# Later low parts on GpSimd in a fused attention and two-layer kernel: one GELU remainder moved behind a slot's other work, seven weight remainders each one slot or more later

## What was changed

It has two parts. In each of the seven halves that have attention beside them, the low part of tile 4 (slot 5) was made between the product of `diagonal_of` 1 and that of `diagonal_of` 2; it is now made behind all GpSimd work of the slot: the product of `diagonal_of` 2 and the multiplication of `k_T` at level 3. In the first half alone, the piece of `w_out` that stood in slot 1 is gone from there, and the pieces behind it move up: piece 8 from slot 1 to 7, piece 9 from slot 7 to 10, and pieces 10 to 15 from slots 10 to 15 to slots 11 to 16. ScalarE's high parts of these pieces move with them.

```
-    by_pool = {0: rows_left[0:1], 1: rows_left[1:2], 7: rows_left[2:3]}
-    by_pool |= {10 + i: rows_left[3 + i:4 + i] for i in range(6)}
+    by_pool = {0: rows_left[0:1], 7: rows_left[1:2]} | {10 + i: rows_left[2 + i:3 + i] for i in range(7)}
...
-    LOW_LAST = (4, 7, 8, 9, 10)
-
-    LOW_BETWEEN = 5
+    LOW_LAST = (4, 5, 7, 8, 9, 10)
...
             def both(n, b, a, n1):
                 for slot in range(SLOTS):
-                    if 1 <= slot <= FT and slot not in LOW_LAST and slot != LOW_BETWEEN:
+                    if 1 <= slot <= FT and slot not in LOW_LAST:
                         gelu_low(n, slot - 1)
                     for s in plan[slot]:
                         step(*s, n1, a, b)
-                        if s == ("diagonal_of", 1):
-                            gelu_low(n, LOW_BETWEEN - 1)
                     if slot in LOW_LAST:
                         gelu_low(n, slot - 1)
                     for i in slot_pieces(n, slot):
                         weight_piece(i)
```

## The computation

```
for t in range(S):
    state = f[:, :, t, :, None] * state + np.einsum('bhd,bhe->bhde', k[:, :, t], v[:, :, t])
    y[:, :, t] = np.einsum('bhd,bhde->bhe', q[:, :, t], state)
x = y.transpose(0, 2, 1, 3).reshape(B * S, H * D)          # 3072 x 384
h = x @ w_in                                               # w_in 384 x 2048
x = (h * (1.0 / (1.0 + np.exp(-1.702 * h)))) @ w_out       # w_out 2048 x 384
p = domain_probs / (domain_probs.sum(-1, keepdims=True) + 1e-09)
for e in range(4):
    out += p[:, e:e + 1] * (np.maximum(x @ w1[e], 0.0) @ w2[e])   # w1 384 x 1024, w2 1024 x 384
```

## The kernel as it stood

| | |
|---|---|
| median of three runs | 1360.35 us (1359.67 to 1360.73) |
| the profiled execution | 1360.73 us, span 1359.0 us, mean granted clock 0.996 |
| TensorE busy | 1330.0 us, 98% of the span |
| VectorE busy | 885.3 us, 65% |
| GpSimd busy | 630.4 us, 46% |
| ScalarE busy | 569.1 us, 42% |
| TensorE on the chain of waits that ended last | 88% |

### Its profile

How to read it: one execution, slowest core, us unless ns; L and a number is a source line. 1 busy time by engine, 2 the same in 40 slices (tenths; PEclk the granted TensorE clock), 3 DMA queues, 4 the chain that set the end, 5 groups by cost and what they waited for, 6 DMA issues and landing times.

```text
span 1359.0 us, 26477 instructions
## 1 busy us (share of the span) xinstructions
PE 1330.0 (98%) x10837; PEld 1236.4 (91%) x10837; DVE 885.3 (65%) x1354; ACT 569.1 (42%) x975; POOL 630.4 (46%) x721
## 2 busy tenths in 40 slices
PE   7799999999999999999999999999999999999999
PEld 6798999999999999998999999999999999999998
DVE  8795748474947483556666666666666666666666
ACT  5574636363636363553233323333333433334341
POOL 8697756575657564656221212121222544444330
PEclk9999999999999999999999999999999999999999
DMA  9535253525252520320101001010001112222211
GB/s 159 111 94 92 71 69 77 72 75 71 74 74 72 75 71 20 95 76 24 35 13 35 15 33 35 12 36 24 24 24 58 36 47 70 71 70 72 69 35 47
DMA packets 240200, 79.34 MB, mean 58 GB/s; under 512 B 189136, under 2 KB 238544, under 8 KB 240080
## 3 DMA queue, kind: packets, MB, share of 16 engines
q1 hardware_dynamic: 201680, 74.11, 23.0%
q10 hardware_dynamic: 38400, 3.55, 2.1%
HBM read 67.83 MB, written 9.78 MB: 57 GB/s over the span
## 4 chain that ended last, share of the span: by engine, by line
PE 88%; ACT 3%; POOL 3%; issue 2%; DVE 1%; SPq 1%; DMA 1%; ACTq 0%; DVEq 0%; POOLq 0%
PE bank L1917 10%; PE bank L1915 10%; PE bank L1916 10%; PE bank L1851 9%; PE bank L1852 9%; PE bank L1850 9%; PE bank L1823 4%; PE bank L1580 4%; PE bank L1582 4%; PE bank L1581 4%; PE bank L1824 4%; PE bank L1825 4%; PE bank L1635 3%; PE bank L1591 1%; PE bank L1781 1%
## 5 line engine op out<-in xcount | busy, mean ns | idle before, releaser
L1529 DVE SCALAR_TENSOR_TENSOR acc<-bank,p_n,acc 128x384 f32<-128x384 f32 x384 | 235.0, 612 | 68.1 <-PE bank L1917 63.0
L1917 PE MATMUL bank<-w_h,h_l 128*128 128x384 f32 x768 | 257.1, 335 | 0.0
L1915 PE MATMUL bank<-w_h,h_h 128*128 128x384 f32 x768 | 257.0, 335 | 0.0
L1916 PE MATMUL bank<-w_l,h_h 128*128 128x384 f32 x768 | 256.9, 334 | 0.0
L1513 DVE TENSOR_TENSOR bank<-bank,x_copy 128x512 f32<-128x512 f32 x192 | 124.6, 695 | 166.0 <-ACT x_copy L1187 102.5
L836 POOL TENSOR_TENSOR g_l<-sig,g_h 128x384 fp32r<-128x384 f32 x128 | 155.6, 1216 | 160.1 <-ACT g_h L1090 159.7
L1852 PE MATMUL bank<-xs,we_l 128*128 128x512 f32 x528 | 206.4, 391 | 0.0
L1851 PE MATMUL bank<-xs,we_h 128*128 128x512 f32 x528 | 206.3, 391 | 0.0
L1850 PE MATMUL bank<-xs,we_h 128*128 128x512 f32 x528 | 205.4, 389 | 0.6 <-issue 0.6
L888 POOL TENSOR_TENSOR we_l<-we_raw,we_h 128x384 fp32r<-128x384 f32 x96 | 96.4, 1031 | 214.6 <-ACT we_h L1155 214.6
L1187 ACT ACTIVATE x_copy<-bank 128x512 f32<-128x512 f32 x144 | 86.2, 598 | 221.6 <-PE bank L1852 221.3
(11 more groups left out here) (156 smaller groups left out, 2391.8 us busy)
## 6 DMA issues: line engine op xcount, KB each, us to landing
we_raw<-in_moe_w SPq DMA_DIRECT2D x32, 384.0 KB, 3.9
w_raw<-in_moe_w SPq DMA_DIRECT2D x32, 384.0 KB, 3.3
v_sb<-in_v SPq DMA_DIRECT2D x48, 96.0 KB, 2.7
x_dram<-work SPq DMA_DIRECT2D x8, 576.0 KB, 4.3
x_raw<-x_dram SPq DMA_DIRECT2D x12, 384.0 KB, 4.3
f_raw<-in_f_logit SPq DMA_DIRECT2D x56, 72.0 KB, 2.2
q_raw<-in_q SPq DMA_DIRECT2D x56, 72.0 KB, 2.0
k_raw<-in_k SPq DMA_DIRECT2D x56, 72.0 KB, 2.0
```

The costliest lines, as they stand in the source:

```text
L1529: dve.scalar_tensor_tensor(acc[:, pr * TT + i, :], y_bank[y % 3][:, 0:DM], p_n[:, col:col + 1], acc[:, pr * TT + i, :], ALU.mult, ALU.add) ...
L1915: pe.matmul(dst, hh, wh, start=f == 0, stop=False)
L1916: pe.matmul(dst, hh, wl, start=False, stop=False)
L1917: last = pe.matmul(dst, hl, wh, start=False, stop=f == 1)
```

## A guess before measuring

TensorE was taken to bound these stages; 1360.35 + 6 (low part) + 5 (weight pieces) - 1 (DMA-late piece) gave about 1370 us, with 1363 to 1377 us holding it 8 times in 10.

## Timing with the edit

New time over old: 1.0087, so slower.

The changed kernel takes 1372.6 us in the median (1370.68 to 1373.21, four runs) against 1360.54 us of before (four runs): ratio 1.0087, 95% interval 1.0072 to 1.0102, 12.1 us slower. Three more executions, the profiled one among them, took 1373.01, 1373.22 and 1376.48 us.

What follows compares the result with a forecast made beforehand.

Steps and rivals of the forecast that it cites:

- TensorE bounds the stage, and each stall moves the end: In these stages TensorE hardly waits, so each stall given it moves the end; work taken off GpSimd gives nothing back.
- The low part of tile 4, booked at 6 us: Slot 5: low part ends after TensorE wants it; 0.6 to 0.95 us in six halves, up to 1.8 in the first.
- The weight pieces, each made one slot or more later, booked at 5 us: First half: stalls for piece 9 (1.3 us), piece 10 and the last piece (at least 1 us), overlapping in part.
- The range for piece 10: First half, wanted at 111.98: stall of 1.9 us if it takes 1 us, 5.2 us if it takes 4.38 us.
- The piece of slot 1, booked at 0: Slot 1, first half: ScalarE and GpSimd are freed of one piece where TensorE does not wait; 0 us.
- Given back by the piece that had waited for its DMA, booked at 1 us: First half: a DMA-late piece moves out of slot 13, which may give back 1 us.
- The strongest other way: VectorE and ScalarE run ahead, TensorE's waits shrink by the new stalls' cost; 1359 us; chance of within 0.2% 0.10.

## Looking back

### Why the prediction was right

The main cause of the 12.1 us is that GpSimd now finishes low parts after TensorE, which has no time to spare there, wants them. In the trace of the changed kernel TensorE waits 8.9 us for the low part of tile 4, which now comes behind the level 3 multiplication, and 6.0 us for the later weight pieces. With the low part moved alone the kernel took 1368.77 us against 1359.63 us, 9.1 us slower; with the pieces moved alone 1368.35 us, 8.7 us slower. Either part alone costs about the same, and together they cost less than their sum, so the 12.1 us can't be divided between them by the times.

**TensorE bounds the stage, and each stall moves the end: right.** In the kernel with the low part moved alone, five waits of 5.39 us together lengthened the five halves in which they lie by 5.6 us; in the changed kernel, five of 5.34 us did so by 6.75 us. In the six kernels without such a wait there the same stretch varies by 1.7 us, so the agreement is no finer than that. In the first half, where TensorE also waits for others, part comes back: with the low part moved in that half alone, a wait of 2.12 us left 1.1 us by the next half and nothing that the times resolve (ratio 0.9999, 0.9990 to 1.0009).

**The low part of tile 4, booked at 6 us: the mechanism right, the size too small.** The prediction had GpSimd finish 0.95 us too late in the second half; TensorE idled 1.31 us there, and 0.92 us where 0.6 us had been booked. The term that was too small is the duration of the low part in its new place. It was taken at about 1 us, as in the row of before, and took 1.50 to 1.52 us in all seven halves: it now begins while VectorE runs a two-input product over data in SBUF (163.19 to 164.36 in the second half). That the product is what stretches it is read from the overlap and was not tested by itself. The restart, by estimate 0.26 us a wait, was not counted. The seven waits come to 8.9 us, and the part alone to 9.1 us of time. What decides is one operation: with the low part moved only behind the product ahead of the level 3 multiplication, TensorE stalled 0.27 us in the first half and not in the six others, and the time was the same (ratio 1.0001, 0.9991 to 1.0011).

**The weight pieces, each made one slot or more later, booked at 5 us: near in the changed kernel, and by luck in part.** The four waits are 1.26, 2.09, 1.28 and 1.36 us, 6.0 us in all, where 1.3, 1.9 to 5.2 and at least 1 us had been named; that of piece 14 was not named. What the pieces add to the low part's cost is 3.0 us by the times (12.1 less 9.1), where 5 less 1 had been booked. The range for piece 10 was the true question. With the pieces moved alone it took 4.17 us beside three predicated copies of VectorE, TensorE stood for 4.47 us and then ran at half clock for about 6 us, and the kernel was 8.7 us slower. With piece 10 made one slot earlier, 1.4 us of that were left (ratio 1.0007, 0.9997 to 1.0016). In the full change the piece took 1.81 us beside the same copies, and it was the low part behind it that took 3.35 us; TensorE waited 2.09 us and the clock held. So the two parts cost 9.1 and 8.7 us alone, 17.8 us, and 12.1 us together. By the two traces, 2.4 us less of waiting for piece 10 and 18 products that were not made at half clock (about 2.7 us, at 0.32 in place of 0.17 us each) are 5.1 of the 5.7 us between. Why the piece fared better there was not tested. It is not when it began: it started 0.38 us behind the first copy, while in the kernel of before and in four others a GpSimd subtraction that started 0.28 to 0.44 us behind that copy took 4.17 to 4.62 us.

**The piece of slot 1, booked at 0: right within the interval.** With that piece alone moved the kernel took 1360.86 us against 1359.63 us (ratio 1.0008, 0.9999 to 1.0018); nothing was gained.

**Given back by the piece that had waited for its DMA, booked at 1 us.** Waits of TensorE of 2.9 us in the first half are gone. Of these, two of 0.76 and 0.42 us (at 130.64 and 135.01 us before) are also gone in both kernels that move the pieces and not the low part, and stay at 0.9 to 1.0 and 0.4 us in both that move the low part and not the pieces. So moving the pieces is worth about the 1 us that was booked; whether it is the piece late by its DMA, or room that the new waits made, was not tested. Another 0.8 us is the wait before the level 6 products, which shrank from 1.16 to 0.34 us wherever the low part moved in the first half.

**The strongest other way** was that the engines behind would run ahead and TensorE's waits would shrink by as much as the new ones cost. That happened only in the first half, and there only in part.

What stays open: the profiled execution took 3.9 us more than the median of its kernel. It shows a stretch of half clock, worth 1.9 us, behind a wait of 2.29 us, and that with the low part moved alone shows one behind 1.91 us, while a wait of 2.12 us in a third kernel was followed by full clock. How often the clock fell there in the timed executions is not shown: their mean granted clocks, 0.995 to 0.998 with the highest in the fastest execution (1370.68 us), do not tell where it fell.

### What to carry to other kernels

Before an operation moves later on a helper engine, compare its new end with the moment at which the bounding engine takes up the result: here 0.8 us of room in the first half and 1.3 or 2.0 us in the six others stood against 2.6 us of work put ahead of it, and in those six one of the two operations (1.0 us) fitted while both did not. Take the duration from its new neighbours, not from its old row, since what another engine runs beside it can make it one and a half to four times as long. And test the parts of a change alone, for the parts need not add up: here they cost 9.1 and 8.7 us alone and 12.1 us together.

### What the runs showed of the hardware

A GpSimd subtraction of 128 x 384 takes 1.0 us by itself and 4.17 us when it begins 0.43 us behind a row of three predicated copies of VectorE (128 x 1024, 3.77 us together); it ends 0.8 us after them. In the changed kernel a piece that began 0.38 us behind the first of these copies took only 1.81 us, the second copy 2.17 us (116.90 to 119.07) in place of about 1.4 us, and the next GpSimd subtraction 3.35 us: the two engines hold each other up, and which one loses is not fixed by the starts shown. Beside a two-input product of VectorE over data in SBUF it takes 1.5 us. Beside predicated copies whose data come from PSUM (`bank`) it kept its 1.02 us in the kernel of before:

```profile
153.85 1.94 DVE L1388 COPY_PREDICATED scores_T<-mask,bank 128x512 f32<-128x512 int32 x3
```

The copies of slot 11 have mask and data in SBUF.

The Trainium skill, page "SBUF — State Buffer", section "Who interferes with whom", says that the port pair which the two engines share is an exclusive lock, and that a VectorE instruction with two SBUF inputs contends with a GpSimd instruction that reads SBUF. The traces agree, with these numbers, and show the predicated copy with two inputs in SBUF among those that hold GpSimd up.

TensorE's granted clock fell to 0.50 (1.2 GHz, products 0.32 us apart) behind waits of 1.91, 2.29 and 4.47 us, and not behind waits of 2.09 and 2.12 us, so the length of one wait alone does not tell. The Trainium skill, page "TensorE: Matmul & The Clock Gate", section "What's actually happening", says that the clock has just two levels and that the point of transition varies between runs. The traces agree on the levels: the clock stands at 1.00 or 0.50, and values between come in windows in which it changed. The different outcomes of like waits fit the second sentence. The half clock cost 1.9 us in the changed kernel's profiled execution.
